# First phase laid out anew: key maxima begun a chunk ahead, two key buffers, low part of q on GpSimd

## The diff under test

k has two buffers in place of one, so k of batch b+1 is loaded at f = 3 of the chunk that works on batch b, and v of batch b+1 in five parts from f = 12. The maxima of the next batch's k are begun in the chunk ahead (f = 8, 9, 11) and their per-partition result is stored at f = 12. It is read back as a 32-partition tile, reduced, transposed, stored again (`kw_scratch`) and broadcast to all partitions, 256 KB in place of 1 MB. For batches 0 and 1 the maxima are spread by PE (`k_broadcast`), now as four plain fp32 matmuls against the identity whose stationary operand is the column of maxima repeated. The pieces of q's softmax stand two to three blocks earlier; the sixteen loads of the transposed q are issued in groups of five. The low part of q moves from VectorE to GpSimd, as do the low parts of all the weights of chunk 0. `kv_product` stands one block later, and so do `qr_transpose` and `xr_product`. The core of the diff:

```diff
-            def load_kv(b):
-                sp.wait_ge(kv_done, b)
-                load_main(K, k, b, k_in)
-                load_rem(K, k, b, k_in)
-                load_v(b)
-
-            def load_v(b):
-                for t in range(TT):
+            def load_k(b):
+                if b > 1:
+                    sp.wait_ge(kv_done, b - 1)
+                load_main(K[b % 2], k, b, k_in[b % 2])
+                load_rem(K[b % 2], k, b, k_in[b % 2])
+
+            def load_v_part(b, t):
+                if t == 0:
+                    sp.wait_ge(kv_done, b)
+                if t < TT:
                     sp.dma_start(V[:, t, :, 0:D],
                                  v[b, :, 0:TOK, :].rearrange("h (p t) d -> p h t d", t=TT)[:, :, t, :]).then_inc(v_in, 16)
-                sp.dma_start(V[0:REM, TT, :, 0:D],
-                             v[b, :, TOK:S, :].rearrange("h p d -> p h d")).then_inc(v_in, 16)
+                else:
+                    sp.dma_start(V[0:REM, TT, :, 0:D],
+                                 v[b, :, TOK:S, :].rearrange("h p d -> p h d")).then_inc(v_in, 16)
+
+            def load_v(b):
+                for t in range(TT + 1):
+                    load_v_part(b, t)
...
             def store_kx(b):
-                sp.wait_ge(kx_ok, b)
+                sp.wait_ge(kx_ok, b - 1)
                 sp.dma_start(kx_dram[:, :], kx[:, :]).then_inc(kx_st, 16)
 
+            def load_ky(b):
+                sp.wait_ge(kx_st, 16 * (b - 1))
+                sp.dma_start(ky[:, :, :], kx_dram.rearrange("(a i) n -> i a n", a=4)).then_inc(ky_in, 16)
+
+            def store_kw(b):
+                sp.wait_ge(kw_ok, b - 1)
+                sp.dma_start(kw_dram.rearrange("(n i) -> n i", i=32), kwt[0:DM // 32, :]).then_inc(kw_st, 16)
+
             def load_kb(b):
-                sp.wait_ge(kx_st, 16 * b)
-                if b > 1:
-                    sp.wait_ge(ktop_ok, b - 1)
-                sp.dma_start(kb[:, :], kx_dram.rearrange("p n -> (p n)").unsqueeze(0).to_broadcast([P, TT * DM])
-                             ).then_inc(kb_in, 16)
+                sp.wait_ge(kw_st, 16 * (b - 1))
+                if b > 2:
+                    sp.wait_ge(ksub_ok, 3 * b)
+                sp.dma_start(kb[:, :], kw_dram.unsqueeze(0).to_broadcast([P, DM])).then_inc(kb_in, 16)
 
             def store_qz(b, n):
                 sp.wait_ge(qz_ok, 4 * (b - 1) + 2 * n + 2)
                 sp.dma_start(qz_dram[n].rearrange("p (u c) -> p u c", u=2),
                              qz[:, 2 * n:2 * n + 2, :]).then_inc(qz_st[n], 16)
 
-            def load_qz(b, n):
-                sp.wait_ge(qz_st[n], 16 * b)
-                for j in range(4):
-                    for u in range(2):
-                        sp.dma_start(qT[32 * j:32 * (j + 1), 2 * n + u, :].rearrange("b (i c) -> b i c", i=4),
-                                     qz_dram[n].rearrange("(i b) (u j c) -> u j b i c", i=4, u=2, j=4)[u, j]
-                                     ).then_inc(qz_in[n], 16)
+            def load_qz(b, first, last):
+                for part in range(first, last):
+                    n, j, u = part // 8, part // 2 % 4, part % 2
+                    if part % 8 == 0:
+                        sp.wait_ge(qz_st[n], 16 * b)
+                    sp.dma_start(qT[32 * j:32 * (j + 1), 2 * n + u, :].rearrange("b (i c) -> b i c", i=4),
+                                 qz_dram[n].rearrange("(i b) (u j c) -> u j b i c", i=4, u=2, j=4)[u, j]
+                                 ).then_inc(qz_in[n], 16)
...
-                    if f == 3:
-                        store_kx(b)
-                    if f == 4:
-                        load_kb(b)
-                    if f == 9 and b + 1 < B:
-                        load_kv(b + 1)
-                    if f == 10:
+                    if b > 1:
+                        if f == 1:
+                            store_kw(b)
+                        if f == 2:
+                            load_kb(b)
+                    if f == 3 and b + 1 < B:
+                        load_k(b + 1)
+                    if f == (10 if c == 0 else 7):
+                        store_qz(b, 0)
+                    if f == (11 if c == 0 else 8):
+                        store_qz(b, 1)
                         if b + 1 < B:
                             load_q(b + 1)
-                        store_qz(b, 0)
-                    if f == 11:
-                        store_qz(b, 1)
-                    if f == 12:
-                        load_qz(b, 0)
-                        load_qz(b, 1)
-                    if f == 13:
+                    if c == 0:
+                        if f == 12:
+                            load_qz(b, 0, 8)
+                        if f == 13:
+                            load_qz(b, 8, 16)
+                    elif f in (9, 10, 11, 12):
+                        load_qz(b, 5 * (f - 9), min(5 * (f - 8), 16))
+                    if b + 1 < B:
+                        if f >= 12:
+                            load_v_part(b + 1, f - 12)
+                        if f == 12:
+                            store_kx(b + 1)
+                        if f == 13:
+                            load_ky(b + 1)
+                    if f == 15:
                         store_xr(b)
                 store_g(c, NF - 1)
+                if b + 1 < B:
+                    load_v_part(b + 1, TT)
...
+            def q_low(b, j):
+                pool.wait_ge(qh_ok, 4 * b + j + 1)
+                nc.gpsimd.tensor_tensor(by_token(qTl[:, j, :]), by_block(qT[:, j, :]),
+                                        by_token(qTh[:, j, :].bitcast(F32)), ALU.subtract).then_inc(ql_ok, 1)
...
-            for f in range(3):
+            for f in range(5):
                 w_low(f)
-            for b in range(1, B):
+            q_sub(1, 0)
+            w_low(5)
+            q_sub(1, 1)
+            w_low(6)
+            q_sub(1, 2)
+            w_low(7)
+            w_low(8)
+            for piece in range(3):
+                q_mul(1, piece)
+                w_low(9 + piece)
+            for f in range(12, NF):
+                w_low(f)
+            for j in range(KT):
+                q_low(1, j)
+            for b in range(2, B):
                 for piece in range(3):
                     q_sub(b, piece)
                 for piece in range(3):
                     q_mul(b, piece)
+                for j in range(KT):
+                    q_low(b, j)
...
-                    if f == 5:
+                    if f == (4 if c == 0 else 2):
                         q_exp(b, 0)
                         q_exp(b, 1)
+                    if f == (5 if c == 0 else 3):
                         q_exp(b, 2)
                     if f == 7:
                         for piece in range(3):
                             k_exp(b, piece)
-                    if f == 10:
+                    if f == 11:
                         kv_high(b)
-                    if f == 11:
+                    if f == 12:
                         qr_copy(b)
-                    if f == 12:
+                    if f == (14 if c == 0 else 12):
+                        q_high(b, 0)
+                        q_high(b, 1)
+                    if f == (14 if c == 0 else 13):
+                        q_high(b, 2)
+                        q_high(b, 3)
+                    if f == 14:
                         xr_copy(b)
-                    if f == 13:
-                        for j in range(KT):
-                            q_high(b, j)
-                    if f == 14:
                         x_high(b, 0)
                         x_high(b, 1)
                     if f == 15:
...
+            def k_main(b, n):
+                dve.wait_ge(k_in[b % 2][n + 1], 16 * (b // 2 + 1))
+                if b > 0:
+                    dve.wait_ge(kt_done, min(b, 2))
+                nc.vector.tensor_reduce(kmax[:, n * HH * D:(n + 1) * HH * D].rearrange("p (h d) -> p h d", h=HH),
+                                        main(K[b % 2])[:, n * HH:(n + 1) * HH, :, :].rearrange("p h t d -> p h d t"),
+                                        AX_X, ALU.max).then_inc(kmain_ok, 1)
+
+            def k_rem(b):
+                dve.wait_ge(k_in[b % 2][0], 16 * (b // 2 + 1))
+                dve.wait_ge(kmain_ok, 2 * (b + 1))
+                nc.vector.tensor_tensor(kmax[0:REM, :], kmax[0:REM, :], flat(K[b % 2], 0), ALU.max).then_inc(kmax_ok, 1)
+
             def k_max(b):
-                for n in range(2):
-                    dve.wait_ge(k_in[n + 1], 16 * (b + 1))
-                    if b == 1:
-                        dve.wait_ge(kt_done, 1)
-                    nc.vector.tensor_reduce(kmax[:, n * HH * D:(n + 1) * HH * D].rearrange("p (h d) -> p h d", h=HH),
-                                            main(K)[:, n * HH:(n + 1) * HH, :, :].rearrange("p h t d -> p h d t"),
-                                            AX_X, ALU.max).then_inc(kmain_ok, 1)
-                dve.wait_ge(k_in[0], 16 * (b + 1))
```

(178 more changed lines are left out.)

48 lines of the change are left out of this document (17 added, 31 removed).

## The computation

```
q_s = exp(q - max(q, axis=-1));  q_s = q_s / (sum(q_s, axis=-1) + 1e-9)     # (8, 8, 576, 64)
k_s = exp(k - max(k, axis=2));   k_s = k_s / (sum(k_s, axis=2) + 1e-9)      # max over the 576 tokens
x   = q_s @ (k_s^T @ v)                                                     # per head; then (4608, 512)
h   = x @ w_in;  g = max(h, 0) + alpha * min(h, 0);  x2 = g @ w_out         # d_ff 2048
h2  = x2 @ w_in2; layer norm of (h2 * softmax(h2)) * g_ln;  out = . @ w_out2   # d_ff 1024
```

## The kernel as it stood

| | |
|---|---|
| time, median of 3 runs | 1365.77 us (1364.99 to 1367.9) |
| the profiled execution's own time, and its span | 1368.05 us, 1366.3 us |
| PE busy | 1259.4 us (92%) |
| VectorE (DVE) busy | 865.5 us (63%) |
| ScalarE (ACT) busy | 507.9 us (37%) |
| GpSimd (POOL) busy | 152.5 us (11%) |
| DMA, mean over the span | 151 GB/s |
| granted TensorE clock, mean | 0.949 |

### One profiled run, no edit

How to read it: one execution, slowest core, us unless ns; L and a number is a source line. 1 busy time by engine, 2 the same in 40 slices (tenths; PEclk the granted TensorE clock), 3 DMA queues, 4 the chain that set the end, 5 groups by cost and what they waited for, 6 DMA issues and landing times.

```text
span 1366.3 us, 16416 instructions
## 1 busy us (share of the span) xinstructions
PE 1259.4 (92%) x6111; PEld 1035.7 (76%) x6111; DVE 865.5 (63%) x1093; ACT 507.9 (37%) x716; POOL 152.5 (11%) x136
## 2 busy tenths in 40 slices
PE   7788888878787899999999999999799999999998
PEld 6566676767676777878888888889588888888887
DVE  7847374747474754668686877767566555555653
ACT  4424132313232333344444444344344444433442
POOL 5111111111111110000000000000121111111110
PEclk8989797979797989999999999999899999999999
DMA  9683837373737336442706154363254444444442
GB/s 205 202 233 105 214 110 215 109 207 117 202 122 201 123 127 231 162 161 101 230 33 225 68 176 133 96 212 116 70 178 142 149 147 138 146 140 152 140 134 73
DMA packets 198958, 206.46 MB, mean 151 GB/s; under 512 B 62041, under 2 KB 146545, under 8 KB 197873
## 3 DMA queue, kind: packets, MB, share of 16 engines
q1 hardware_dynamic: 198848, 205.63, 48.9%
q10 hardware_dynamic: 48, 0.01, 0.0%
HBM read 122.17 MB, written 83.42 MB: 150 GB/s over the span
## 4 chain that ended last, share of the span: by engine, by line
PE 67%; DVE 14%; DMA 9%; SPq 6%; ACT 2%; issue 2%; POOL 0%; DVEq 0%; ACTq 0%
PE ps_y L1602 5%; PE ps_y L1603 5%; PE ps_y L1601 5%; PE ps_y L1552 5%; PE ps_y L1554 5%; PE ps_y L1556 5%; PE ps_y L1470 4%; PE ps_y L1471 3%; PE ps_y L1472 3%; DMA qz_scratch<-qz 3%; DMA kb<-kx_scratch 3%; PE ps_h L1576 2%; PE ps_h L1581 2%; PE ps_h L1577 2%; PE ps_m L1552 2%; PE ps_m L1554 2%
## 5 line engine op out<-in xcount | busy, mean ns | idle before, releaser
L1470 PE MATMUL ps_y<-X,W 128*128 128x512 f32 x576 | 235.3, 409 | 6.9 <-DVE gst L1119 3.2
L1471 PE MATMUL ps_y<-X,W 128*128 128x512 f32 x576 | 231.0, 401 | 0.0
L1472 PE MATMUL ps_y<-X,W 128*128 128x512 f32 x576 | 230.1, 399 | 0.0
L1119 DVE SCALAR_TENSOR_TENSOR gst<-gst,nslope,ps_y 128x512 f32<-128x512 f32 x144 | 105.5, 739 | 143.6 <-ACT gst L781 143.2
L781 ACT ACTIVATE gst<-ps_y 128x512 f32<-128x512 f32 x144 | 85.4, 594 | 288.2 <-PE ps_y L1472 225.1
L1470 PEld LDWEIGHTS ps_y<-X,W 128*128 128x128 f32 x576 | 113.2, 196 | 35.3 <-DVE gst L1119 4.3
L1472 PEld LDWEIGHTS ps_y<-X,W 128*128 128x128 f32 x576 | 112.2, 195 | 24.5
L1471 PEld LDWEIGHTS ps_y<-X,W 128*128 128x128 f32 x576 | 112.8, 196 | 23.3
L699 POOL TENSOR_TENSOR x2lb<-x2r,x2hb 128x512 fp32r<-128x512 f32 x36 | 47.1, 1309 | 710.6 <-ACT x2hb L913 710.6
L1552 PE MATMUL ps_y<-rh,WOc 128*128 128x512 f32 (+1 forms) x320 | 117.8, 368 | 1.4 <-DVE rl L1227 1.4
L1554 PE MATMUL ps_y<-rl,WOc 128*128 128x512 f32 (+1 forms) x320 | 117.7, 368 | 0.0
(11 more groups left out here) (182 smaller groups left out, 2377.5 us busy)
## 6 DMA issues: line engine op xcount, KB each, us to landing
g_scratch<-gst SPq DMA_DIRECT2D x144, 256.0 KB, 2.1
RX<-g_scratch SPq DMA_DIRECT2D x36, 512.0 KB, 3.7
z_scratch<-zb SPq DMA_DIRECT2D x35, 512.0 KB, 2.6
zt<-z_scratch SPq DMA_DIRECT2D x140, 128.0 KB, 2.8
RY<-g_scratch SPq DMA_DIRECT2D x18, 512.0 KB, 4.8
RZ<-g_scratch SPq DMA_DIRECT2D x18, 512.0 KB, 4.9
x2r<-y_scratch SPq DMA_DIRECT2D x36, 256.0 KB, 3.1
K<-k_dram SPq DMA_DIRECT2D x16, 512.0 KB, 5.3
```

The costliest lines, as they stand in the source:

```text
L1119: nc.vector.scalar_tensor_tensor(gst[:, n % 3, :], gst[:, n % 3, :], nslope[:, f:f + 1], ps_y[:, f % 4, :], ALU.mult, ALU.add).then_inc(g_ ...
L1470: nc.tensor.matmul(o, W1[:, f, 0, a, :], x[:, 0, a, :], start=(a == 0), stop=False)
L1471: nc.tensor.matmul(o, W1[:, f, 0, a, :], x[:, 1, a, :], start=False, stop=False)
L1472: mm = nc.tensor.matmul(o, W1[:, f, 1, a, :], x[:, 0, a, :], start=False, stop=(a == KT - 1))
```

## On the chip

New time over old: 0.9202, so faster.

The kernel after takes 1256.49 us (median of 4 runs, 1255.54 to 1258.61) against 1365.38 us (4 runs, 1364.65 to 1367.9): a ratio of 0.9202, with a 95% interval of 0.9185 to 0.9218, 108.9 us less. The prediction was 1264 us, with a range of 1246 to 1294.

What follows compares the result with a forecast made beforehand. PE was taken to bound the first seven chunks: six saving 16.5 us each, less about 1 us each, chunk 0 about 10 us and the prologue about 1 us made 104 us, and 1262 us; predicted 1264 us, range 1246 to 1294.

Steps and rivals of the forecast that it cites:

- PE's work at full clock: Attention chunk after the change: matmuls, `kv_product` 3.6 us, `x_product` 2.7 us, small transposes and products about 2 us; some 52 us.
- the six later chunks: Chunks 1 to 6: each saves 68.65 - 52 = 16.5 us, 99 us in all, less about 1 us each.
- the prologue and chunk 0: Start of the kernel: chunk 0 saves about 10 us, the prologue about 1 us without the diagonals.
- The 1 us a chunk set aside for short waits: The six later chunks: about 1 us each taken off the saving for short waits that remain.
- PE sets the pace: First seven chunks of the kernel before: PE paces them, standing idle twice in each chunk.
- its two waits: PE idle at `kv_product` for k's exponentials, 32.1 us in all, and at `x_product` for q's low part, 38.1 us.
- The slow clock as a cost of its own: Attention chunks before: granted clock falls with the waits, 0.88 against 0.96 in a chunk without attention.
- Both waits off the path: `kv_product` and `x_product`: key maxima begun a chunk ahead and earlier q take both waits off the path.
- q loads that begin three blocks earlier in groups of five: Before `x_product`: loads begin earlier in groups, so q's low part on idle POOL is due about when f = 14 ends.
- two waits of 2 to 3 us: Chunk 0: waits stay, from the 3.87 us reduction ahead of a transpose and from late q, with some slow clock behind.
- The DMA share: In a chunk: rises from 0.56 to about 0.7, which the queues were expected to carry.
- The way to the other side: SyncE's queue holds back g's three buffers, ACT and PE wait in every block: about 1400 us; chance of slower 0.03.

## Afterwards

### Why the prediction was right, and where its reasons were not

**The size was right because PE's own work was summed rightly.** The prediction set a chunk after the change to PE's work at full clock, 52 us; it measured 51.5 us, with PE busy for all of it. Foretold were 93 us for the six later chunks and 11 us for the prologue and chunk 0; measured were 95.7 us over six intervals and 15.0 us ahead of them. The 10 us that it gave chunk 0 came from no working, so that this part came near is luck. The 1 us a chunk set aside for short waits was not needed: the trace shows none in chunks 1 to 6.

**The main cause** of the 109 us is that the chain of VectorE, DMA and SyncE's queue that paced the first seven chunks became shorter than PE's work. In the kernel before, a chunk took 68.65 us, of which PE was busy 57.57; after, it took 51.5 us, and PE was busy for all of it. The chain ran: key maxima at the start of the chunk, a trip through DRAM with a 1 MB broadcast (6.0 us), a 3.75 us reduction, k's exponentials, `kv_product`, then 8.4 us in which SyncE issued k and v for the next batch, a store of q that took 7.3 us to land behind them, sixteen loads of q issued in 7.4 us, and `x_product`. Three groups of edits cut it. A version with k loaded early into a second buffer, v in parts, and the prologue and chunk 0's keys of the kernel after, but with the later keys and q as before, took 1329 us: 15 us of those 36 came ahead of the first `x_product` of chunk 0, and 24 us in the six intervals behind it, from the loads. Beginning the key maxima a chunk ahead as well gave 1280 us; q's earlier softmax, with its loads in groups and the low parts on POOL, gave 1256 us. The shares hold for this order of the steps: keys and loads alone saved 86 us, q's side alone 34, more together than the 109 of the whole.

**"PE sets the pace" was wrong of the kernel before.** The prediction took PE as the pacer of the first seven chunks and its two waits as time added to PE's work. PE was busy for 92% of the span, yet only 67% of the chain that ended last went through it. With 42 useless matmuls put into PE's two waits in every chunk the kernel before took 1364.7 us, against 1366.0 without them. PE sets the pace in the kernel after, where 91% of that chain goes through it.

**The slow clock as a cost of its own was wrong of the kernel before.** The prediction read the clock of 0.88 beside the waits and took it for lost time that would come back with them. The useless matmuls raised it to 0.95, and the time stayed. Part 1 of the Trainium skill's page "TensorE: Matmul & The Clock Gate" (section "HAM oscillation — how this bites in real kernels") counts half of the throttled time as added to the run; by that rule the dummies should have shortened the kernel, and in this case they did not. But where PE is the pacer the cost is real. In a version of the kernel after that takes the key maxima in the same chunk, PE waited 2.6 us in one chunk, `kv_product` ran at a granted clock of 0.50, that is 1.2 GHz, for 5.96 us in place of 3.58, and the chunk took 58.4 us; 12 useless matmuls in front brought it to 54.2 us and the kernel from 1281.2 to 1270.5 us. The granted clock of 0.91 over 58.3 us of that chunk comes to 10.5 us at 1.2 GHz, and half of that, an estimate by the same rule, is 5.2 us; measured were 58.4 - 51.5 - 2.6 = 4.3 us, so there the trace comes near the rule. The total did not suffer from either error, since 68.65 - 52 is the difference between the old chain and PE's work, however it is divided.

**"Both waits off the path" was right; which edits do it was partly wrong.** The early start of the keys is needed: without it, and with q's maxima and exponentials one block later, the kernel took 1281.2 us and waited for the keys, 15.0 us in all. For `x_product` the prediction named q loads that begin three blocks earlier in groups of five, and POOL for q's low part. Put back one at a time, the loads in one go at their old place took 1259.1 us and the low part on VectorE 1254.5 us, against 1256.5; the first had 5.0 us of waits at `x_product`, so the groups may be worth some 3 us, and the move to POOL nothing that can be seen. Nor does the second trip through DRAM matter: with one trip and the 1 MB broadcast it took 1257.3 us.

**What was not seen** is the burst in which SyncE issued the loads of k and v, ahead of the store of q. The trace of before had a sign of it: the last interval from one `x_product` to the next, in which no next batch is loaded, took 62.8 us and not 69. Moving the burst four blocks later did not help (1368.0 us): the waits at `x_product` fell from 38.1 to 15.4 us, but ACT's waits for stores of g rose from 24.2 to 61.7 us in three chunks, and those at `kv_product` from 32.1 to 50.1. What helped was spreading the loads, k to an early place by its second buffer and v in parts: with the later keys and q as before, the intervals that had a burst became 5.0 us shorter on average, and the last one did not.

**Chunk 0** went as foretold, with two waits of 2 to 3 us: they were 3.3 us at the transpose of the maxima and 2.9 us at `x_product`. Moving those pieces by one block gave 1252.3 us, the fastest version that was run, 4.2 us below the kernel after; 2.6 us came back as a wait for a weight's low part.

**The DMA share** was foretold at 0.7 and measured at 0.67. The way to the other side, SyncE's queue holding back g's buffers, did not come: in a chunk of the kernel after the store of q lands in 2.9 us and g's in 2.3, and PE does not wait. Its price was also added up wrongly: 3 us in eight blocks of seven chunks is 168 us, which gives 1430 us on top of 1262 and not 1400.

### What to carry to other kernels

A busy share of 92% did not make PE the pacer. Put useless work into its idle time: if the kernel takes as long as before, the chain runs elsewhere, and a low clock there costs nothing; if it gets faster, the clock was on the path. Once a chain has several links on different engines, don't price each wait and add: set the new time to the work of the engine that will pace it, and ask of every other chain only whether it fits under that. A burst of transfers that one engine issues in program order is paid by what stands behind it: here by the store of q at one place and by the stores of g at the other. Spreading it helped, moving it did not.

### What the runs showed of the hardware

- **VectorE stood still for POOL.** In each of six chunks a 64x512 subtraction with both inputs in SBUF took 2.04 us after the change; in the first of them it ended 0.54 us behind POOL's instruction, which had begun 0.41 us before it; one block later, with POOL idle, it took 0.68 us. The Trainium skill, "SBUF — State Buffer", section "Who interferes with whom", says that a VectorE instruction with two SBUF inputs and a GpSimd instruction that reads SBUF exclude each other for a whole instruction; the traces agree. The kernel's time was the same (1256.9 us).
- **The same load took SyncE longer to issue in a burst, and took longer to land.** From the DMA view, issue and landing of the same 256 KB load of v (count, KB, median us to landing), 180 to 250 us of the kernel before and 92 to 144 us of the kernel after:

```profile
V<-v_dram SPq DMA_DIRECT2D x4, 256.0 KB, 5.8
qz_scratch<-qz SPq DMA_DIRECT2D x2, 512.0 KB, 7.3
```

```profile
V<-v_dram SPq DMA_DIRECT2D x4, 256.0 KB, 3.3
qz_scratch<-qz SPq DMA_DIRECT2D x2, 512.0 KB, 2.9
```

In the burst, behind three loads of k, four loads of v kept SyncE for 5.38 us, 1.3 us each; spread over the chunk each took it 0.43 to 0.45 us. What makes the difference was not tried; sixteen q loads of 64 KB in one go took 0.47 us each. Two of the loads of the kernel after:

```profile
131.33 0.45 SPq L384 DMA_DIRECT2D V<-v_dram  x1
...
133.42 0.43 SPq L384 DMA_DIRECT2D V<-v_dram  x1
```

- **Waits of nearly one length were followed by different clocks.** In the version with the loads and the key side changed but q as before, PE waited 2.18 us in one chunk and 2.30 us in the next:

```profile
141.18 0.80 PE L1486 MATMUL ps_h<-qTh,kvh 128*128 128x512 f32 x1 [2.18 <-DVE qTl L1131]
...
196.84 0.50 PE L1486 MATMUL ps_h<-qTh,kvh 128*128 128x512 f32 x1 [2.30 <-DVE qTl L1131]
```

The windows right behind them show a granted clock of 0.50 and of 1.00:

```profile
141.20:144.60 3.40, 3.40 (x8) 2.73 (x9) 0.80 (x2) 0.93 (x2) 0.00 (x0) 0.50 0.66 160
...
196.80:200.20 3.40, 3.36 (x15) 2.79 (x16) 0.99 (x2) 1.07 (x3) 0.00 (x0) 1.00 0.71 173
```

The length of the wait alone does not decide it; what does was not tried.
